# Second MLP of a fused attention kernel: two first products in a row at a chunk's beginning

## What was changed

In the second MLP (`layer` 1), step 3 of every chunk gives its first product alone. Step 4 gives its first product, and then the second products of steps 0 and 1. From step 5 on the order is as before, and no instruction is added or removed. All waits are those of the two functions and stay as they were.

```diff
             def mlp_step(layer, c, f, start=False):
                 first_product(layer, c, f)
+                if layer and f == YLAG:
+                    return
+                if layer and f == YLAG + 1:
+                    second_product(layer, c, 0)
                 if f >= YLAG:
                     second_product(layer, c, f - YLAG)
                 elif not start:
                     second_product(layer, c - 1, FT + f - YLAG)
                 elif layer:
                     second_product(layer - 1, CHUNKS - 1, FT + f - YLAG)
```

## The computation

```python
# 1536 tokens, d_model 512, d_ff 2048
x = attention(q, k, v, centroids)      # 1536 x 512
h = x @ w_in;  x = softplus(h) @ w_out           # first MLP
h = x @ moe2_w_in                                # second MLP: first product
P = a[0] + a[1]*h + a[2]*h**2 + a[3]*h**3
Q = 1.0 + abs(b[0])*abs(h) + abs(b[1])*h**2
g = P / (Q + 1e-6)
out = g @ moe2_w_out                             # second product
```

## Where the time went without the edit

| | |
|---|---|
| time, median of 3 runs (lowest to highest) | 816.38 us (815.26 to 817.37) |
| the profiled execution: its own time / its span | 817.26 us / 815.5 us |
| TensorE matmul busy | 771.5 us, 95% of the span |
| VectorE, ScalarE, GpSimd busy | 540.8, 493.1, 334.0 us |
| TensorE's share of the chain that ended last | 74% |
| mean granted TensorE clock | 0.995 |

### Profiler output for the unedited kernel

The page is one execution under the profiler, slowest core; times in us unless marked ns, Lnnn a source line. Parts: engine busy times, 40 slices in busy tenths (PEclk is TensorE's granted clock), DMA queues, the critical chain, the costliest instruction groups (busy, mean ns, idle before and its releaser), DMA issues.

```text
span 815.5 us, 13549 instructions
## 1 busy us (share of the span) xinstructions
PE 771.5 (95%) x4337; PEld 666.4 (82%) x4337; DVE 540.8 (66%) x1055; ACT 493.1 (60%) x973; POOL 334.0 (41%) x352
## 2 busy tenths in 40 slices
PE   3799999899899999999999999989998999999997
PEld 1656666666665999999999999989997999999996
DVE  3868888888876663433343355567887667877885
ACT  3767777777776433433343343366776777777774
POOL 2545545545544780000000036655444444454443
PEclk9999999999999999999999999999999999999999
DMA  6566466466451230000000034410001001000001
GB/s 183 115 153 154 104 161 150 107 161 161 96 124 62 78 104 1 2 1 1 0 0 0 0 100 122 114 52 1 1 1 39 1 1 39 0 0 23 15 0 39
DMA packets 24465, 50.26 MB, mean 62 GB/s; under 512 B 3952, under 2 KB 6000, under 8 KB 24432
## 3 DMA queue, kind: packets, MB, share of 16 engines
q1 hardware_dynamic: 24400, 49.81, 23.7%
q10 hardware_dynamic: 32, 0.05, 0.0%
HBM read 26.25 MB, written 3.15 MB: 36 GB/s over the span
## 4 chain that ended last, share of the span: by engine, by line
PE 74%; DVE 10%; ACT 6%; issue 5%; DMA 1%; POOL 1%; ACTq 1%; SPq 0%; DVEq 0%; POOLq 0%
PE bank_s L1074 28%; PE bank_t L1031 14%; PE bank_o L1031 14%; PE bank_t L955 6%; PE bank_o L973 5%; PE bank_s L931 4%; DVE el_q L863 3%; DVE neg_max L706 2%; DVE el_q L856 1%; DVE el_p L859 1%; ACT el_r L621 1%; ACT el_r L619 1%; ACT probs L492 1%; PE bank_o L907 1%; ACT clT L485 1%
## 5 line engine op out<-in xcount | busy, mean ns | idle before, releaser
L351 POOL TENSOR_SCALAR probs<-probs,row_inv 128x768 f32<-128x768 f32 x96 | 92.3, 962 | 126.3 <-DVE row_inv L719 126.3
L492 ACT ACTIVATE probs<-bank_s,neg_max 128x768 f32<-128x768 f32 x96 | 86.4, 900 | 36.1 <-DVE neg_max L706 35.5
L417 POOL TENSOR_TENSOR el_q<-el_a,el_v 128x384 f32<-128x384 f32 x64 | 66.2, 1034 | 91.7 <-ACT el_v L600 91.7
L955 PEld LDWEIGHTS bank_t<-ident,probs 128*128 128x128 f32 x576 | 63.6, 142 | 47.8 <-issue 29.0
L397 POOL TENSOR_TENSOR win_lo<-stage,win_hi 128x512 fp32r<-128x512 f32 x16 | 21.3, 1332 | 192.1 <-DVE win_hi L813 192.1
L706 DVE TENSOR_REDUCE neg_max<-bank_s 128x1 f32<-128x768 f32 x96 | 91.3, 951 | 10.8 <-PE bank_s L931 8.9
L931 PE MATMUL bank_s<-k_op,q_op 80*128 80x384 f32 (+1 forms) x384 | 93.9, 366 | 3.8 <-DMA k_op<-clT 2.3
L955 PE MATMUL bank_t<-ident,probs 128*128 128x128 f32 x576 | 82.9, 280 | 12.7 <-ACT probsT L503 12.1
L1074 PE MATMUL bank_s<-g_hi,wout_hi 128*128 128x384 f32 x256 | 86.1, 336 | 0.0
L1031 PE MATMUL bank_o<-x_hi,win_lo 128*128 (+1 forms) x256 | 86.1, 336 | 0.0
L1031 PE MATMUL bank_t<-x_hi,win_lo 128*128 (+1 forms) x256 | 86.1, 336 | 0.0
(11 more groups left out here) (110 smaller groups left out, 1708.6 us busy)
## 6 DMA issues: line engine op xcount, KB each, us to landing
stage<-in_w SPq DMA_DIRECT2D x32, 256.0 KB, 3.1
stage<-in_m SPq DMA_DIRECT2D x32, 256.0 KB, 2.7
k_op<-k_hi SPq DMA_DIRECT2D x32, 192.0 KB, 3.3
q_op<-q_hi SPq DMA_DIRECT2D x16, 384.0 KB, 4.8
raw_q<-in_qT SPq DMA_DIRECT2D x8, 384.0 KB, 3.3
raw_k<-in_kT SPq DMA_DIRECT2D x8, 384.0 KB, 4.0
k_op<-k_lo SPq DMA_DIRECT2D x16, 192.0 KB, 5.0
q_op<-q_lo SPq DMA_DIRECT2D x16, 192.0 KB, 5.2
```

Source lines behind the costliest of these rows:

```text
L351: pool.tensor_scalar(probs[:, t % 4], probs[:, t % 4], row_inv[:, t % 4:t % 4 + 1], 1.0, ALU.mult, ALU.mult).then_inc(normed, 1)
L417: pool.tensor_tensor(el_q[:, f % 4], el_a[:, f % 2], el_v[:, f % 2], ALU.mult).then_inc(r_den, 1)
L492: act.activation(probs[:, t % 4].rearrange("p (i n) -> p i n", i=2), bank_s[:, 2 * (t % 2):2 * (t % 2) + 2, 0:HALF], ACT.Exp, bias=neg_max ...
L955: last = pe.transpose(bank_t[:, i, j * P:(j + 1) * P], probs[:, t % 4, k:k + P], ident[:])
```

## A guess before measuring

The prediction took TensorE to set the second MLP's pace, with two waits to fill. Gains of 2.0 us at the first chunk's end, 1.0 of clock and 1.0 at the border sum to 4.0: 816.4 - 4.0 = 812.4 us, between 810.2 and 815.9.

## Measured

Run time stayed within half a per cent, up by 0.5%.

The changed kernel takes 819.96 us (median; 818.65 to 822.29) where the kernel before takes 816.38 us. The ratio is 1.005, with a 95% interval of 1.0029 to 1.0071: slower by half a per cent. The profiled execution after has a span of 820.5 us against 815.5 us. Of these 5.0 us, 2.3 us lie ahead of the second MLP, which the change doesn't touch (its first g is made at 540.23 instead of 537.91 us, and the profiled execution was the longest of the seven). From there to TensorE's last matmul the kernel before took 273.3 us (537.91 to 811.21) and the changed one 276.0 us (540.23 to 816.26): 2.7 us more, of the 3.6 us between the medians. On the page of the profile, TensorE's share of the chain of work that ended last falls from 74% to 51%, and VectorE's rises from 10% to 23%.

What follows compares the result with a forecast made beforehand.

Steps and rivals of the forecast that it cites:

- the 4.0 us forecast: Whole second MLP: 2.0 us at the first chunk's end, 1.0 us of clock, 1.0 us at the MLP border; 0.5%.
- TensorE sets the pace: Second MLP: step 3's first product runs without a gap, about 2.1 us; TensorE stands still only twice, 2.6 and 2.8 us.
- 2.1 of the 2.8 us at the first chunk's end are hidden, and the low clock behind it is spared: First chunk's end: step 4's first product fills the gap, counted 2.0 us; most of 1.55 us clock loss spared, counted 1.0.
- About 1 us kept at the border between the MLPs: Border between MLPs: 2.1 us could be hidden, but step 1's second product may wait for g; counted 1.0 us.
- The other two chunk ends have no wait: Second MLP, the chunk ends after the first: read as showing no wait before the change; no gain counted there.
- The strongest other side: Border and first chunk's end: step 1's g late, wait moves to its second product, clock falls, 816.0 us; same 0.28.

## Review

### Why the prediction was wrong

The main cause: the second MLP is not paced by TensorE alone. A ring of work through VectorE, ScalarE and GpSimd makes g, the input of the second products. Whenever VectorE's last product of a step starts just behind GpSimd's denominator, it is held up by it (1.40 instead of 0.56 us), and the ring takes 4.16 us a step, hardly less than TensorE's 4.20 us. With the emptying of the banks, 1.88 us of VectorE, a chunk of the changed kernel took the ring 67.9 us, where TensorE's 16 steps make 67.2 us. The changed order brought TensorE forward but not g, and it shortened the pause at the first chunk's end, and took away the low clock behind it, in which the ring had caught up before. TensorE then paid at the end, with waits for g and a low clock. The number that shows it: with the denominator started after that product, by exchanging two instructions on ScalarE, the changed order takes 811.31 us instead of 819.96, while the order before takes 813.37 instead of 816.38. With g made in time the reordering brings 2.1 us, half of the 4.0 us forecast; without that it costs 3.6 us.

- "TensorE sets the pace": this is the step that failed. It was read from a first product without a gap and from TensorE's two waits only. What the other engines had in reserve was not asked. While the product is held up, their ring gains 0.04 us a step on TensorE, against the 1.88 us that emptying the banks takes from VectorE at each chunk's beginning, in the ring itself.
- "2.1 of the 2.8 us at the first chunk's end are hidden, and the low clock behind it is spared": as far as that place goes the mechanism held. The wait fell to 1.58 us, with the clock at 1.00. Only it was no gain, because step 4's first product, late behind the pause and its low clock, was what had moved the denominator away from the product. With that first product early, the product stayed at 1.40 us in chunks 1 to 3, save steps 2 and 15 of each. The low clock had its part: with the change in the first chunk alone the pause there was 3.67 us, but at full clock, and the product stayed long behind it.
- "About 1 us kept at the border between the MLPs": the wait there fell from 2.62 to 0.54 us, 0.87 us came back at step 2's second product, and with the change in the first chunk of the second MLP alone the rest came back at that chunk's end (3.7 instead of 2.8 us): 817.18 us, no change.
- "The other two chunk ends have no wait": they had none because the ring had caught up by then. In the changed kernel it hadn't, and they wait 0.70 and 0.51 us.
- The end was not looked at. Steps 13 to 15 have no first products between their second products, so TensorE wants a g every 2.1 us there, and what the ring lacks comes out. The forecast had no term for it. The changed order reached step 12 of the last chunk 2.14 us earlier than before, counted from the first g, and lost 4.87 us from there on: 3.2 us of waiting and 1.7 us of low clock. With the change in chunks 1 to 3 alone this end was there as well (2.7 us of waits), and the time was 818.87 us.
- The strongest other side was named as a wait that moves from step 0's second product to step 1's, at 816.0 us. A wait did move, but to step 2 and to the last steps, and with a low clock of its own, so it was more than an even exchange.

The Trainium skill, on the page "SBUF — State Buffer", section "Who interferes with whom", says that a VectorE instruction with two SBUF inputs contends with a GpSimd instruction that reads SBUF. The same section of the Trainium skill says that the order of issue decides which of the two is blocked. The traces agree with both: the product reads two SBUF tiles, and started 0.02 us behind the denominator it ended 0.41 us after it (566.88 and 566.47 us); at step 15 of chunk 2 of the changed kernel it started 0.03 us ahead (743.49 and 743.52 us), took 0.56 us, and the denominator took 1.41 us instead of 1.02. An operation of VectorE that reads one input from PSUM took 0.62 us beside GpSimd's low part, no longer than usual.

What stays open: the exchange on ScalarE also brings forward, by 0.6 us, the line from which VectorE computes the numerator, and no run parts the two. The ring's time speaks for the product alone: in the kernel before, with ScalarE's order as it was, it took 3.78 and 3.79 us at the two steps (chunk 2, 11 to 13) where the product had just become short, and 3.77 to 3.79 us with the exchange. Not explained by anything here are the 2.3 us by which the profiled execution was later ahead of the second MLP, and why a pause is followed by the low clock in one execution and not in another.

### What to carry to other kernels

Before filling an engine's idle time, measure the round trip of the work that feeds it: that an engine works without a gap says nothing when a ring of other engines takes as long (here 4.16 against 4.20 us a step, and 67.9 against 67.2 us a chunk). Look at what happens where the overlap ends, at the last steps: there a feeder that is late shows in full. And where one instruction has two durations in one trace (0.56 and 1.40 us), find what starts just ahead of the long ones; separating these two was worth more (3.0 us on the order before, 8.7 us on the changed order) than the reordering (2.1 us at best).

### What the runs showed of the hardware

- A few hundredths of a microsecond decide who waits. With the denominator 0.02 to 0.03 us ahead, the product took 1.41 us; with the product 0.03 us ahead, 0.56 us. Once begun, the slow order repeats itself every step, because both instructions follow from the same exponential on ScalarE; in the kernel before it came back in chunks 2 and 3 and ended there at steps 11 and 12, once the ring had caught up with TensorE's first products.
- A pause of TensorE does not settle by its length whether the clock falls. After 2.62 us (the border, kernel before) and after 3.67 us (first chunk's end, change in the first chunk alone) the granted clock stayed at 1.00, that is at 2.4 GHz; after 2.63 us at the same border with the two ScalarE instructions exchanged it was 0.50, that is 1.2 GHz, and so it was after 2.71 us there with the change in chunks 1 to 3 alone, and after 1.79 us at the end of the changed kernel.
